# Rows turned by plain transposes; transposed gate logits from stationary gate weights, taken by VectorE

## The chip, the cores and the metric

The kernel runs on one core of a Trainium2 chip. The metric is the device time of one execution in microseconds. Three runs of the kernel before took 851.31, 851.16 and 850.79 us; the median is 851.16 us.

## What is computed

Attention runs over 4 batches of 8 heads with 576 positions and head size 64. Each head has two branches whose outputs are added: a local one (a position sees its neighbours less than 4 away) and a pooled one (q, k and v averaged over groups of 4 positions, softmax over 144 groups, result repeated 4 times). The 2304 x 512 result `x` goes through a gate:

```python
logits = x @ w_gate                      # 2304 x 8
expert_idx = np.argmax(logits, axis=1)
probs = np.exp(logits - logits.max(-1, keepdims=True))
probs /= probs.sum(-1, keepdims=True) + 1e-09
gate_w = probs[np.arange(N), expert_idx]
# the chosen expert: relu(x @ w1[e]) @ w2[e], times gate_w
```

Every token is sent to one expert of 8 (512 to 1024 to 512), and the result goes through a last dense block (512 to 2048 to 512 with a clamped square). All inputs and the output are float32.

## The kernel before, in words

The work has three stages in one program: attention (about 0 to 150 us), the experts, the dense block. Between attention and the experts VectorE works out from the logits which token goes where (the routing).

**Attention** goes over 16 head pairs `m` (4 per batch, index `j` in the batch). The first pair and the last three are written out, twelve run in a hardware loop `Fori` of three rounds with four pairs each. Each engine has its own hand-written order in its function `pair`, and semaphores hold them together. TensorE in `pair` (L1282): `turn_qk` (q and k of pair m+2 turned, L1188), `turn_local` (local probabilities turned, L1223), `turn_rows` (the finished columns of pair m-1 turned to rows, L1278), `turn_pooled` (pooled probabilities turned, L1236), `local_scores` (L1198) and `pooled_scores` (L1209) of pair m+2, then `local_values` (L1252) and `pooled_values` (L1263) of pair m. The last pair's rows are turned after everything else.

The output of a pair lies in `x_cols` as 128 columns (two heads of 64) by 576 tokens, with the columns on partitions. `turn_rows` multiplies six blocks of 96 tokens, each stationary, by `turn`, 128 x 136: the identity in its first 128 columns, the eight columns of `w_gate` of this pair behind. So one matmul gives 96 rows of `x` and this pair's share of their logits. ScalarE's `take_rows` (L710) copies both, three blocks at a time, from the PSUM banks `tr[0]` and `tr[1]` to `xb`; SyncE stores the 128 columns of each block to `x_nat` in HBM. When a batch is done, GpSimd's `sum_logits` (L569 to L573) adds the four pairs' shares into `lg`. After the last batch VectorE starts the routing at L988.

The other lines that matter here: GpSimd fills `turn` with four copies of the identity (L490) and in its `pair` pools q, normalises the probabilities (L540, L545), pools v (L553, L558) and subtracts maxima (L533), then makes the low part of one block of expert weights (L524). ScalarE takes the turned local probabilities (L715), the rows (L710), makes the pooled exponentials (L696), takes the turned pooled probabilities (L720), casts expert weights (L750) and scales the pooled output (L701). VectorE copies turned probabilities (L923), pools k (L887), sums (L909), takes reciprocals (L913, L917, L919), finds maxima (L893 to L900) and adds the pooled to the local output into `x_cols` (L929). `turn_rows` waits for both halves of L929 of its pair, and for VectorE's two copies L923 of the next pair, because it overwrites the two banks that they read. `hold` is a wait with an added count.

Of the kernel before, what the change touches and what calls it, by code (L numbers as in the profile page):

```python
# [25 lines left out]
ALU = mybir.AluOpType  # L26
# [3 lines left out]
P = 128  # L30
# [3 lines left out]
B, H, S, D = 4, 8, 576, 64  # L34
# [3 lines left out]
TQ = 96  # L38
NT = S // TQ
HT = NT // 2  # L40
# [3 lines left out]
FIRST = 5  # L44
LB = 3
CQ = 48
PC = G // CQ
LQ = 2 * NT // 3
EPS = 1e-9
PAIRS = H // 2  # L50
N_PAIRS = B * PAIRS
# [4 lines left out]
N, DM, E, F = B * S, 512, 8, 1024  # L56
# [12 lines left out]
GROUPS = TILES // GT  # L69
KFF = FF // P  # L70
SPARE = 16
PER = 4
REST = {12: (6, 0), 13: (7, 1), 14: (14, 2), 15: (15, 3)}
AT_ENDS = {1: (12,), 2: (13,), 3: (14, 15)}
# [14 lines left out]
def write_program(nc, ctx, q, k, v, w_gate, w1, w2, w_in, w_out, out, x_nat, y_rows):  # L89
# [52 lines left out]
    x_cols = sb("x_cols", [P, S])  # L142
# [6 lines left out]
    rden = [sb(f"rden{i}", [P, NB]) for i in range(2)]  # L149
    rpden = [sb(f"rpden{i}", [P, PC]) for i in range(2)]  # L150
    mask = sb("mask", [P, NB, W])
    turn = sb("turn", [P, PAIRS, P + E])
    xb = sb("xb", [TQ, NT, PAIRS, P + E])
    lg2 = sb("lg2", [TQ, NT, 2, E])
    lg = sb("lg", [TQ, TT, E])

    row_id = sb("row_id", [TQ, 1])
# [135 lines left out]
    pool_cols_done = sem("pool_cols_done")  # L293
    rows_full = sem("rows_full")
    rows_evac = sem("rows_evac")
    turn_ready = sem("turn_ready")
    x_stored = [sem(f"x_stored{j}") for j in range(PAIRS)]
    lg_step = sem("lg_step")
    lg_done = sem("lg_done")


# [56 lines left out]
    def hold(eng, which, value):  # L358

        eng.wait_ge(which, value)  # L360
        eng.sem_inc(passed, 1)
# [5 lines left out]
    def _(sp):  # L367
# [21 lines left out]
        load_qk(2, 0)  # L389
        load_v(0, 0)  # L390
        with nc.allow_non_contiguous_dma(reason="eight words per row of w_gate, once"):
            sp.dma_start(turn[:, :, P:P + E], w_gate.rearrange("(c p) e -> p c e", p=P)).then_inc(wg_loaded, 16)
        load_v4(1, 1)
        sp.wait_ge(tp_full, 6)
        load_qk(3, 1)
# [2 lines left out]
        def store_rows(b, j):  # L398
            hold(sp, rows_evac, 2 * (4 * b + j) + 4)
            sp.dma_start(x_nat.rearrange("(b t p) n -> p b t n", t=NT, p=TQ)[:, bass.ds(b, 1), :, P * j:P * j + P].rearrange("p b t n -> p (b t) n"),  # L400
                         xb[:, :, j, 0:P]).then_inc(x_stored[j], 16)

        def pair(m, i, left):
            if left >= 2:
# [65 lines left out]
    def _(pool):  # L470
# [15 lines left out]
        for i in range(2):  # L486
            pool.memset(qd[i][:, G:], 0.0).then_inc(consts_ready, 1)
            pool.memset(prob[i][:, :, W:], EPS).then_inc(consts_ready, 1)
        for c in range(PAIRS):
            pool.tensor_copy(turn[:, c, 0:P], ident[:]).then_inc(turn_ready, 1)  # L490


        pool.memset(mhalf[:], -0.5).then_inc(tables_const, 1)
# [72 lines left out]
            pool.wait_ge(q2_step, m + 1)  # L566
            pool.tensor_tensor(qd[par][:, 0:G], q2[:, :, 0], q2[:, :, 1], ALU.add).then_inc(pooled_q, 1)

        def sum_logits(b):  # L569
            pool.wait_ge(rows_evac, 2 * (4 * b + 3) + 4)  # L570
            pool.tensor_tensor(lg2[:], xb[:, :, 0:2, P:P + E], xb[:, :, 2:4, P:P + E], ALU.add).then_inc(lg_step, 1)
            pool.wait_ge(lg_step, b + 1)
            pool.tensor_tensor(lg[:, bass.ds(NT * b, NT), :], lg2[:, :, 0, :], lg2[:, :, 1, :], ALU.add).then_inc(lg_done, 1)  # L573

        def pair(m, i, k2, left):
            if left >= 2:
                pool_q(m + 2, i % 2)
# [5 lines left out]
            if left >= 2:  # L583
                subtract_max(m + 2, i % 2)

        pool.sem_inc(lg_done, 1)
        pool.sem_inc(first_lo, STG)
        pool_q(0, 0)
        subtract_max(0, 0)
# [7 lines left out]
        with pool.Fori(0, B - 1) as b:  # L597
            for i in range(1, 5):
                pair(4 * b + i, i, 2 * b + (i + 1) // 2, 2)
                first_low(PER * b + i - 1, (0, 2 * b, 2 * b + 1, NW1 + 2 * b, NW1 + 2 * b + 1)[i], i - 1)  # L600
            sum_logits(b)
        for i in range(1, 4):
            pair(4 * (B - 1) + i, i, 2 * (B - 1) + (i + 1) // 2, 3 - i)
            for k in AT_ENDS[i]:
                first_low(k, *REST[k])
        sum_logits(B - 1)


        pool.wait_ge(slot_tok_done, 1)
# [66 lines left out]
    def _(act):  # L676
# [26 lines left out]
        def take_rows(b, j, h):  # L703
            m = 4 * b + j
            if h == 0:
                act.wait_ge(x_stored[j], 16 * b + 16)
                if j == 0:
                    act.wait_ge(lg_done, b + 1)
            act.wait_ge(rows_full, 2 * m + h + 1)
            act.copy(xb[:, HT * h:HT * h + HT, j, :],  # L710
                     tr[h][0:TQ, 0:HT * (P + E)].rearrange("p (i c) -> p i c", i=HT)).then_inc(rows_evac, 1)

        def take_local(m):
            act.wait_ge(lt_full, 3 * m + 3)
# [161 lines left out]
    def _(dve):  # L876
# [34 lines left out]
        def local_reciprocals(m, par):  # L911
            dve.wait_ge(den_step, 2 * m + 2)
            dve.reciprocal(rden[par][:], den[par][:]).then_inc(rden_done, 1)  # L913

        def pooled_reciprocals(m, par):
            dve.wait_ge(pexp_done, PC * m + PC)
            dve.tensor_scalar(pden1[:], pden[par][:], EPS, None, ALU.add).then_inc(pden_step, 1)  # L917
            dve.wait_ge(pden_step, m + 1)
            dve.reciprocal(rpden[par][:], pden1[:]).then_inc(rpden_done, 1)  # L919
# [11 lines left out]
                              pool_cols[:, lo // FACTOR:hi // FACTOR].unsqueeze(2).to_broadcast([P, (hi - lo) // FACTOR, FACTOR]),  # L931
                              ALU.add).then_inc(xo_evac, 1)

        def pair(m, i, left):
            for u in range(2):
                take_local(m, u)
            if i == 0:
                pooled_reciprocals(0, 0)
                pooled_max(1, 1)
            if left == 0:  # L940
                dve.wait_ge(tables_const, 14)
                dve.tensor_copy(row_number[:], iota[:].unsqueeze(2).to_broadcast([TQ, P, TT])).then_inc(row_numbers_done, 1)
            if left >= 2:
                pool_k(m + 2, i % 2)
            if left >= 1:
                for h in range(2):
                    local_sum(m + 1, (i + 1) % 2, h)
                local_reciprocals(m + 1, (i + 1) % 2)
                pooled_reciprocals(m + 1, (i + 1) % 2)
            if left >= 2:  # L950
                bands(m + 2, i % 2)
            for h in range(2):
                add_pooled(m, h)
# [13 lines left out]
        pair(0, 0, 2)  # L967
        with dve.Fori(0, B - 1) as b:
            for i in range(1, 5):
                pair(4 * b + i, i, 2)  # L970
        for i in range(1, 4):
            pair(4 * (B - 1) + i, i, 3 - i)


        steps = [0]
# [8 lines left out]
            return a[:].unsqueeze(2).to_broadcast([TQ, TT, E])  # L984

        dve.wait_ge(row_numbers_done, 1)
        dve.wait_ge(lg_done, B + 1)
        then(dve.tensor_reduce(lmax[:], lg[:], AX, ALU.max))  # L988
        dve.tensor_tensor(shifted[:], lg[:], per_tile(lmax), ALU.subtract).then_inc(shifted_done, 1)

# [177 lines left out]
    def _(pe):  # L1168
# [70 lines left out]
        def local_values(m, par, k2):  # L1239
            pe.wait_ge(v_loaded[par], 64 * (k2 + 1))  # L1240
            for t in range(NB):
                h = t // FIRST
                if t == 0:
                    pe.wait_ge(turned_dve, 2 * m + 1)
                elif t == LB:
                    pe.wait_ge(turned_dve, 2 * m + 2)
                elif t == 2 * LB:
                    pe.wait_ge(turned_act, 3 * m + 1)
                c = t - FIRST * h
                for hh in range(2):  # L1250
                    col = t % LB * P + BQ * hh
                    e = pe.matmul(xo[h][D * hh:D * hh + D, c * BQ:(c + 1) * BQ], vw[par][:, t, D * hh:D * hh + D],  # L1252
                                  probT[t // LB][:, col:col + BQ], start=True, stop=True)
                if t in (FIRST - 1, NB - 1):
                    e.then_inc(xo_full, 1)

        def pooled_values(m, par):
# [6 lines left out]
                                  turned[:, :, BQ * hh:BQ * hh + CQ], start=(kc == 0), stop=(kc == 1))  # L1264
            e.then_inc(pool_full, 1)

        def turn_rows(m, j, last=False):
            for h in range(2):
                pe.wait_ge(xo_evac, 2 * m + h + 1)
                if not last:  # L1270
                    pe.wait_ge(turned_dve, 2 * m + 3 + h)
                elif h == 0:
                    pe.wait_ge(turned_act, 3 * m + 3)
                else:
                    pe.wait_ge(rows_evac, 2 * m + 2)
                for i in range(HT):
                    t = HT * h + i
                    e = pe.matmul(tr[h][0:TQ, i * (P + E):(i + 1) * (P + E)], x_cols[:, t * TQ:(t + 1) * TQ], turn[:, j, :],  # L1278
                                  start=True, stop=True)
                e.then_inc(rows_full, 1)  # L1280

        def pair(m, i, half_batches, ahead=True):  # L1282
            if ahead:
                turn_qk(m + 2, i % 2, half_batches + (i + 2) // 2)
            turn_local(m, i % 2, ahead)
            turn_rows(m - 1, i - 1)
            turn_pooled(m, i % 2, True)
            if ahead:
                for h in range(2):
                    local_scores(m + 2, i % 2, h)  # L1290
                pooled_scores(m + 2, i % 2)
            local_values(m, i % 2, half_batches + i // 2)
            pooled_values(m, i % 2)
# [18 lines left out]

        first_pair()
        pe.wait_ge(wg_loaded, 16)
        pe.wait_ge(turn_ready, PAIRS)
        with pe.Fori(0, B - 1) as b:
            for i in range(1, 5):
                pair(4 * b + i, i, 2 * b)
        for i in range(1, 4):
            pair(4 * (B - 1) + i, i, 2 * (B - 1), i < 2)  # L1320
        turn_rows(N_PAIRS - 1, PAIRS - 1, True)


        pe.wait_ge(tables_const, 14)
# [177 lines left out]
```

## Time and profile before

| what | value |
|---|---|
| median of three runs | 851.16 us |
| profiled execution | 852.87 us |
| its span, first to last instruction | 850.9 us |
| outside the span | 2.0 us |
| PE busy | 815.0 us (96%) |
| POOL busy | 458.4 us (54%) |
| DVE busy | 402.8 us (47%) |
| ACT busy | 305.2 us (36%) |
| mean granted TensorE clock | 0.989 |

The shares are means over three stages with different limits. The change touches the attention stage and its end alone, so the rows below are read from the first 151 us. A float32 matmul leaves two instruction records, a float32 transpose one.

### The profile page before, as it was taken

Reading aid. Unit: us, or ns where it says so; the run is one execution under the profiler, and the core shown is the slowest. Engines: PE = TensorE matmul, PEld = TensorE weight load, DVE = VectorE, ACT = ScalarE, POOL = GpSimd, SP = SyncE. Lnnn points to the kernel's source line nnn. Section 1 sums busy time; section 2 is a strip of 40 time slices with the busy share of each in tenths; the row PEclk is TensorE's granted clock in tenths of the full one; section 3 lists DMA queues with packets and bytes.
Section 4 is the critical chain, followed back from the end, with each engine's and each line's share of the span. In section 5 each row is a group of like instructions: output and inputs, shape, how many; then the busy total and the mean of one; then the engine's idle time right before and its main releaser. Section 6 shows DMA issues by size and latency. Waiting matters only on the chain.

```text
span 850.9 us, 17456 instructions
## 1 busy us (share of the span) xinstructions
PE 815.0 (96%) x5506; PEld 712.7 (84%) x5507; DVE 402.8 (47%) x745; ACT 305.2 (36%) x661; POOL 458.4 (54%) x492
## 2 busy tenths in 40 slices
PE   6999998499999999999999999999999999999995
PEld 6888887378888888888789999989989999998985
DVE  4878886746545554555452433333333232233221
ACT  4676766022343233432233323223324233323221
POOL 6999997279888557875555214214223223213222
PEclk9999999699999999999999999999999999999998
DMA  7888874276766346653441002002002001000000
GB/s 171 208 215 220 215 184 117 60 233 221 217 206 199 125 147 214 188 167 136 137 136 65 1 1 75 0 1 75 1 1 75 0 0 43 31 0 25 13 1 37
DMA packets 108454, 88.49 MB, mean 104 GB/s; under 512 B 66368, under 2 KB 80192, under 8 KB 108416
## 3 DMA queue, kind: packets, MB, share of 16 engines
q10 hardware_dynamic: 23040, 41.95, 15.8%
q1 hardware_dynamic: 81936, 34.67, 15.6%
q0 software_dynamic: 3440, 11.38, 4.0%
q8 instruction: 22, 0.36, 0.2%
q14 instruction: 16, 0.13, 0.0%
HBM read 72.87 MB, written 15.10 MB: 103 GB/s over the span
## 4 chain that ended last, share of the span: by engine, by line
PE 82%; POOL 7%; DVE 4%; issue 3%; ACT 2%; DMA 1%; POOLq 0%; SPq 0%; ACTq 0%; DVEq 0%
PE tp L1345 12%; PE tp L1347 12%; PE tp L1346 12%; PE pt L1347 5%; PE pt L1346 5%; PE pt L1345 5%; PE xo L1345 5%; PE xo L1347 5%; PE xo L1346 4%; PE sc L1346 3%; PE sc L1347 3%; PE sc L1345 3%; PE pt L1389 2%; POOL prob L540 1%; POOL v L553 1%
## 5 line engine op out<-in xcount | busy, mean ns | idle before, releaser
L650 POOL TENSOR_TENSOR act_s<-act_f,act_s 128x384 fp32r<-128x384 f32 x96 | 97.4, 1017 | 279.2 <-ACT act_s L864 279.1
L518 POOL TENSOR_TENSOR wts<-stage,wts 128x512 fp32r<-128x512 f32 x144 | 184.9, 1305 | 64.6 <-ACT wts L741 63.5
L741 ACT CAST wts<-stage 128x512 fp32r<-128x512 f32 x144 | 88.9, 621 | 195.1 <-DMA stage<-in_moe_w 90.8
L1345 PE MATMUL tp<-x2T,wts 128*128 128x384 f32 x384 | 130.8, 341 | 0.3 <-DVE act_f L1150 0.3
L862 ACT ACTIVATE clamped<-clamped,mhalf 128x384 f32<-128x384 f32 x96 | 59.2, 617 | 199.8 <-DVE clamped L1146 199.8
L1347 PE MATMUL tp<-x2T,wts 128*128 128x384 f32 x384 | 129.0, 336 | 0.0
L1346 PE MATMUL tp<-x2T,wts 128*128 128x384 f32 x384 | 128.8, 335 | 0.0
L1146 DVE TENSOR_SCALAR clamped<-tp 128x384 f32<-128x384 f32 x96 | 53.5, 557 | 149.6 <-PE tp L1347 149.6
L1150 DVE SCALAR_TENSOR_TENSOR act_f<-tp,clamped 128x384 f32<-128x384 f32 x96 | 53.5, 558 | 66.6 <-ACT clamped L862 66.6
L1347 PE MATMUL pt<-wts,act_s 128*128 128x512 f32 x192 | 75.4, 393 | 0.0
L1346 PE MATMUL pt<-wts,act_s 128*128 128x512 f32 x192 | 75.2, 392 | 0.0
L1345 PE MATMUL pt<-wts,act_s 128*128 128x512 f32 x192 | 74.7, 389 | 0.0
L1345 PEld LDWEIGHTS tp<-x2T,wts 128*128 128x128 f32 x384 | 72.2, 188 | 2.6 <-DVE act_f L1150 0.6
L1346 PEld LDWEIGHTS tp<-x2T,wts 128*128 128x128 f32 x384 | 72.2, 188 | 1.0
L1347 PEld LDWEIGHTS tp<-x2T,wts 128*128 128x128 f32 x384 | 72.1, 188 | 0.0
L864 ACT CAST act_s<-act_f 128x384 fp32r<-128x384 f32 x96 | 49.3, 513 | 59.9 <-DVE act_f L1150 59.9
L1345 PE MATMUL xo<-wts,hT 128*128 x168 | 67.7, 403 | 3.1 <-issue 2.6
L1345 PE MATMUL tp<-wts,xT 128*128 x168 | 67.3, 401 | 1.7 <-issue 0.9
L1347 PE MATMUL xo<-wts,hT 128*128 x168 | 65.8, 391 | 0.0
L1347 PE MATMUL tp<-wts,xT 128*128 x168 | 65.6, 390 | 0.0
L1346 PE MATMUL xo<-wts,hT 128*128 x168 | 65.5, 390 | 0.0
L1346 PE MATMUL tp<-wts,xT 128*128 x168 | 65.5, 390 | 0.0
(196 smaller groups left out, 1477.1 us busy)
## 6 DMA issues: line engine op xcount, KB each, us to landing
stage<-in_moe_w ACTq DMA_DIRECT2D x128, 256.0 KB, 3.0
y_rows<-xg SPq DMA_DIRECT2D x21, 260.0 KB, 3.3
x<-y_rows SPq DMA_DIRECT2D x6, 780.0 KB, 4.3
qn<-in_q SPq DMA_DIRECT2D x32, 144.0 KB, 3.6
kn<-in_k SPq DMA_DIRECT2D x32, 144.0 KB, 4.5
v<-in_v SPq DMA_DIRECT2D x16, 288.0 KB
x_nat<-xb SPq DMA_DIRECT2D x16, 288.0 KB, 3.3
stage<-in_moe_w_in ACTq DMA_DIRECT2D x16, 256.0 KB, 2.6
```

What stands on the lines that cost most here:

```text
L518: pool.tensor_tensor(wts[:, par, 1, cols], stage[:, n % STG, :], wts[:, par, 0, cols], ALU.subtract).then_inc(lo_done, 1)
L540: pool.tensor_tensor(local, local, rden[par][:, blocks].unsqueeze(2).to_broadcast([P, n, W]), ALU.mult).then_inc(norm_done, 1)
L650: pool.tensor_tensor(act_s[f % 4][:, 1, :], act_f[f % 4][:], act_s[f % 4][:, 0, :], ALU.subtract).then_inc(act_lo, 1)
L741: act.copy(wts[:, par, 0, n * CH:(n + 1) * CH], stage[:, n % STG, :]).then_inc(hi_done, 1)
L862: act.activation(clamped[f % 2][:], clamped[f % 2][:], ACT.Square, bias=mhalf[:], scale=0.5).then_inc(square_done, 1)
L864: act.copy(act_s[f % 4][:, 0, :], act_f[f % 4][:]).then_inc(act_hi, 1)
L1146: dve.tensor_scalar(clamped[f % 2][:], src, -1.0, 1.0, ALU.max, ALU.min).then_inc(clamp_done, 1)
L1150: dve.scalar_tensor_tensor(act_f[f % 4][:], src, -1.0, clamped[f % 2][:], ALU.max, ALU.add).then_inc(act_done, 1)
L1345: pe.matmul(o, stationary(0), moving(0), start=start, stop=False)
L1346: pe.matmul(o, stationary(1), moving(0), start=False, stop=False)
L1347: return pe.matmul(o, stationary(0), moving(1), start=False, stop=stop)
L1389: e = pe.transpose(hT_ps[half][:, k * P:(k + 1) * P], hs[:, kk * P:(kk + 1) * P], ident[:])
```

## The change

`turn` goes. `turn_rows` now does plain transposes of the six blocks, 96 x 128 each. The logits come from a function of their own: `gate_w` holds the eight gate columns of each pair, padded with zeros to 32. `gate_logits` multiplies them, stationary, with a third of the 576 tokens at a time; the three products go to partitions 0, 32 and 64 of bank `xo[1]`, so each uses its own 32 columns of the array. VectorE takes the 96 x 192 result into `lgT` (copy for the first pair of a batch, add for the others). `turn_logits` transposes a batch of `lgT` in two halves, and VectorE copies the 48 wanted numbers per row to `lg`. Batches 0 to 2 are turned in the last pair, batch 3 after it. GpSimd's `sum_logits` and its waits go.

```diff
-    turn = sb("turn", [P, PAIRS, P + E])
-    xb = sb("xb", [TQ, NT, PAIRS, P + E])
-    lg2 = sb("lg2", [TQ, NT, 2, E])
+    gate_w = sb("gate_w", [P, PAIRS, GW])            # GW = 32
+    xb = sb("xb", [TQ, NT, PAIRS, P])
+    lgT = sb("lgT", [3 * GW, B, LT])                 # LT = 192
...
+            sp.wait_ge(gate_w_clear, 1)
+            sp.dma_start(gate_w[:, :, 0:E], w_gate...).then_inc(wg_loaded, 16)
...
-        for c in range(PAIRS):
-            pool.tensor_copy(turn[:, c, 0:P], ident[:]).then_inc(turn_ready, 1)
+        pool.memset(gate_w[:], 0.0).then_inc(gate_w_clear, 1)
...
-        def sum_logits(b):
-            pool.wait_ge(rows_evac, 2 * (4 * b + 3) + 4)
-            pool.tensor_tensor(lg2[:], xb[:, :, 0:2, P:P + E], xb[:, :, 2:4, P:P + E], ALU.add).then_inc(lg_step, 1)
-            pool.wait_ge(lg_step, b + 1)
-            pool.tensor_tensor(lg[:, bass.ds(NT * b, NT), :], lg2[:, :, 0, :], lg2[:, :, 1, :], ALU.add).then_inc(lg_done, 1)
...
-                if j == 0:
-                    act.wait_ge(lg_done, b + 1)
...
+        def take_logits(m, b, j):                    # VectorE, between L913 and L917 of the next pair
+            into, turned = lgT[:, bass.ds(b, 1), :]..., xo[1][0:3 * GW, LG_AT:LG_AT + LT]
+            hold(dve, lgT_full, m + 1)
+            if j == 0:
+                dve.tensor_copy(into, turned).then_inc(lgT_taken, 1)
+            else:
+                dve.wait_ge(lgT_taken, m)
+                dve.tensor_tensor(into, turned, into, ALU.add).then_inc(lgT_taken, 1)
+        def take_batch(b):
+            bank = (sc[0], sc[1], pool_sc, sc[0])[b]
+            dve.wait_ge(lg_full, b + 1)
+            dve.tensor_copy(lg[:, NT * b:NT * b + NT, :]..., bank[0:TQ, 0:2 * 3 * GW]...[:, :, :, 0:E]).then_inc(lg_done, 1)
...
+                if t == FIRST and not (isinstance(m, int) and m == 0):
+                    pe.wait_ge(lgT_taken, m)         # in local_values
...
+        def gate_logits(m, j):
+            hold(pe, xo_evac, 2 * m + 2)
+            for g in range(3):
+                e = pe.matmul(xo[1][GW * g:GW * g + GW, LG_AT:LG_AT + LT], gate_w[:, j, :], x_cols[:, LT * g:LT * g + LT],
+                              start=True, stop=True)
+            e.then_inc(lgT_full, 1)
+        def turn_logits(b):
+            bank = (sc[0], sc[1], pool_sc, sc[0])[b]
+            pe.wait_ge(lgT_taken, PAIRS * b + PAIRS)
+            for c in range(2):
+                e = pe.transpose(bank[0:TQ, 3 * GW * c:3 * GW * c + 3 * GW], lgT[:, b, c * TQ:c * TQ + TQ], ident[0:3 * GW, 0:3 * GW])
+            e.then_inc(lg_full, 1)
         def turn_rows(m, j, last=False):
+            if last:
+                gate_logits(m, j)
...
-                    e = pe.matmul(tr[h][0:TQ, i * (P + E):(i + 1) * (P + E)], x_cols[:, t * TQ:(t + 1) * TQ], turn[:, j, :], ...)
+                    e = pe.transpose(tr[h][0:TQ, i * P:(i + 1) * P], x_cols[:, t * TQ:(t + 1) * TQ], ident[:])
                 e.then_inc(rows_full, 1)
+            if not last:
+                gate_logits(m, j)
...
+                for b in range(B - 1):               # last pair, after turn_local
+                    turn_logits(b)
...
         turn_rows(N_PAIRS - 1, PAIRS - 1, True)
+        pe.wait_ge(lg_done, 1)
+        turn_logits(B - 1)
```

## Rows read from the trace of the kernel before

**Rows 1.** Windows: stretch, its length, busy us (x instructions) per engine, clock, DMA.
```profile
28.40:62.00 33.60, 33.56 (x527) 29.02 (x528) 26.61 (x62) 24.21 (x78) 31.81 (x42) 1.00 0.87 214
128.50:150.20 21.70, 17.42 (x262) 15.16 (x260) 13.45 (x28) 12.90 (x39) 16.66 (x21) 1.00 0.40 106
```

**Rows 2.** Timeline of PE: start us, length us, line; first and last loop start, one pair.
```profile
28.40 1.63 PE L1278 MATMUL tp<-turn,x_cols 128*96 128x136 f32 x12
...
86.44 1.63 PE L1278 MATMUL tp<-turn,x_cols 128*96 128x136 f32 x12
87.91 0.49 PE L1236 MATMUL pt<-ident,pool_prob 128*72 128x128 f32 x3
88.24 0.49 PE L1236 MATMUL tp<-ident,pool_prob 128*72 128x128 f32 x3
88.66 1.35 PE L1198 MATMUL sc<-qk 64*64 64x72 f32 x36
89.84 0.90 PE L1209 MATMUL pt<-kd,qd 64*64 64x144 f32 x12
90.67 1.27 PE L1252 MATMUL xo<-probT,vw 72*64 72x64 f32 x36
91.77 0.66 PE L1263 MATMUL xo<-pool_probT,vd 72*64 72x144 f32 x8
92.36 0.72 PE L1188 MATMUL tp<-ident,qn 96*128 96x96 f32 x6
...
94.33 0.49 PE L1223 MATMUL pt<-ident,prob 128*72 128x128 f32 x3
94.76 1.63 PE L1278 MATMUL tp<-turn,x_cols 128*96 128x136 f32 x12
...
127.99 1.60 PE L1278 MATMUL tp<-turn,x_cols 128*96 128x136 f32 x12
```

**Rows 3.** Timeline of POOL, the same columns; a round of the loop ends.
```profile
118.92 1.27 POOL L524 TENSOR_TENSOR wts<-stage,wts 128x512 f32 x1
...
126.81 1.28 POOL L524 TENSOR_TENSOR wts<-stage,wts 128x512 f32 x1
...
128.87 0.66 POOL L565 TENSOR_TENSOR q<-qk 128x288 f32<-128x288 f32 x1
```

**Rows 4.** Timeline of all engines; in brackets the idle time before, and its releaser.
```profile
87.47 0.50 ACT L710 COPY xb<-tp 96x408 f32<-96x408 f32 x1 [0.45 <-PE tp L1278]
...
88.35 0.22 DVE L913 RECIPROCAL rden<-den 128x9 f32<-128x9 f32 x1
...
89.08 1.02 DVE L917 TENSOR_SCALAR pden<-pden 128x3 f32<-128x3 f32 x1 [0.52 <-ACT pool_prob L696]
...
94.15 1.02 DVE L923 COPY probT<-tp 72x384 f32<-72x384 f32 x2 [0.45 <-PE tp L1223]
```

**Rows 5.** Timeline of all engines, the last two pairs and the start of routing.
```profile
136.99 0.49 ACT L710 COPY xb<-tp 96x408 f32<-96x408 f32 x1 [0.59 <-PE tp L1278]
...
140.21 0.29 ACT L701 ACTIVATE pool_cols<-xo 128x144 f32<-128x144 f32 x1
...
143.99 0.47 ACT L720 COPY pool_probT<-pt 72x384 f32<-72x384 f32 x1 [0.47 <-PE pt L1236]
...
146.57 0.82 DVE L929 TENSOR_TENSOR x_cols<-xo,pool_cols 128x320 f32<-128x320 f32 x2 [2.43 <-ACT pool_cols L701]
147.11 1.40 PEld L1278 LDWEIGHTS tp<-turn,x_cols 128*96 128x96 f32 x12 [1.41 <-DVE x_cols L929]
...
149.35 0.39 POOL L571 TENSOR_TENSOR lg<-xb 96x96 f32<-96x96 f32 x1 [1.03 <-ACT xb L710]
...
150.20 0.35 DVE L988 TENSOR_REDUCE lmax<-lg 96x24 f32<-96x192 f32 x1 [2.81 <-POOL lg L573]
```

**Rows 6.** Timeline of POOL at the start of the program.
```profile
4.47 0.99 POOL L490 COPY turn<-ident 128x128 f32<-128x128 f32 x4
...
7.56 0.66 POOL L565 TENSOR_TENSOR q<-qk 128x288 f32<-128x288 f32 x1 [0.42 <-ACT qk L681]
```

More of the change, by code:

```diff
@@ L71 @@
 SPARE = 16
+GW = 32
+LT = S // 3
+LG_AT = 256
 PER = 4
@@ L295, in write_program @@
     rows_evac = sem("rows_evac")
-    turn_ready = sem("turn_ready")
+    gate_w_clear = sem("gate_w_clear")
+    lgT_full = sem("lgT_full")
+    lgT_taken = sem("lgT_taken")
+    lg_full = sem("lg_full")
     x_stored = [sem(f"x_stored{j}") for j in range(PAIRS)]
-    lg_step = sem("lg_step")
     lg_done = sem("lg_done")
@@ L391, in _ @@
         with nc.allow_non_contiguous_dma(reason="eight words per row of w_gate, once"):
-            sp.dma_start(turn[:, :, P:P + E], w_gate.rearrange("(c p) e -> p c e", p=P)).then_inc(wg_loaded, 16)
+            sp.wait_ge(gate_w_clear, 1)
+            sp.dma_start(gate_w[:, :, 0:E], w_gate.rearrange("(c p) e -> p c e", p=P)).then_inc(wg_loaded, 16)
         load_v4(1, 1)
@@ L400, in store_rows @@
             sp.dma_start(x_nat.rearrange("(b t p) n -> p b t n", t=NT, p=TQ)[:, bass.ds(b, 1), :, P * j:P * j + P].rearrange("p b t n -> p (b t) n"),
-                         xb[:, :, j, 0:P]).then_inc(x_stored[j], 16)
+                         xb[:, :, j, :]).then_inc(x_stored[j], 16)
         def pair(m, i, left):
@@ L584, in pair @@
                 subtract_max(m + 2, i % 2)
-        pool.sem_inc(lg_done, 1)
         pool.sem_inc(first_lo, STG)
@@ L600, in _ @@
                 first_low(PER * b + i - 1, (0, 2 * b, 2 * b + 1, NW1 + 2 * b, NW1 + 2 * b + 1)[i], i - 1)
-            sum_logits(b)
         for i in range(1, 4):
@@ L605, in _ @@
                 first_low(k, *REST[k])
-        sum_logits(B - 1)
         pool.wait_ge(slot_tok_done, 1)
@@ L706, in take_rows @@
                 act.wait_ge(x_stored[j], 16 * b + 16)
-                if j == 0:
-                    act.wait_ge(lg_done, b + 1)
             act.wait_ge(rows_full, 2 * m + h + 1)
             act.copy(xb[:, HT * h:HT * h + HT, j, :],
-                     tr[h][0:TQ, 0:HT * (P + E)].rearrange("p (i c) -> p i c", i=HT)).then_inc(rows_evac, 1)
+                     tr[h][0:TQ, 0:HT * P].rearrange("p (i c) -> p i c", i=HT)).then_inc(rows_evac, 1)
         def take_local(m):
@@ L932, in add_pooled, with pair @@
                               ALU.add).then_inc(xo_evac, 1)
-        def pair(m, i, left):
+        def take_logits(m, b, j):
+            into, turned = lgT[:, bass.ds(b, 1), :].rearrange("p o n -> p (o n)"), xo[1][0:3 * GW, LG_AT:LG_AT + LT]
+            hold(dve, lgT_full, m + 1)
[7 more added lines that the diff above has]
+            dve.wait_ge(lg_full, b + 1)
+            dve.tensor_copy(lg[:, NT * b:NT * b + NT, :].rearrange("p (g c) e -> p c g e", c=2),
+                            bank[0:TQ, 0:2 * 3 * GW].rearrange("p (c g e) -> p c g e", c=2, g=3)[:, :, :, 0:E]).then_inc(lg_done, 1)
+        def pair(m, i, left, b=None):
             for u in range(2):
@@ L942, in pair @@
                 dve.tensor_copy(row_number[:], iota[:].unsqueeze(2).to_broadcast([TQ, P, TT])).then_inc(row_numbers_done, 1)
+                for done in range(B - 1):
+                    take_batch(done)
             if left >= 2:
@@ L948, in pair @@
                 local_reciprocals(m + 1, (i + 1) % 2)
+            if b is not None:
+                take_logits(m - 1, b, i - 1)
+            if left >= 1:
                 pooled_reciprocals(m + 1, (i + 1) % 2)
@@ L969, in _ @@
             for i in range(1, 5):
-                pair(4 * b + i, i, 2)
+                pair(4 * b + i, i, 2, b)
         for i in range(1, 4):
-            pair(4 * (B - 1) + i, i, 3 - i)
+            pair(4 * (B - 1) + i, i, 3 - i, B - 1)
+        take_logits(N_PAIRS - 1, B - 1, PAIRS - 1)
+        take_batch(B - 1)
         steps = [0]
@@ L986, in _ @@
         dve.wait_ge(row_numbers_done, 1)
-        dve.wait_ge(lg_done, B + 1)
+        dve.wait_ge(lg_done, B)
         then(dve.tensor_reduce(lmax[:], lg[:], AX, ALU.max))
@@ L1277, in turn_rows @@
                     t = HT * h + i
-                    e = pe.matmul(tr[h][0:TQ, i * (P + E):(i + 1) * (P + E)], x_cols[:, t * TQ:(t + 1) * TQ], turn[:, j, :],
-                                  start=True, stop=True)
+                    e = pe.transpose(tr[h][0:TQ, i * P:(i + 1) * P], x_cols[:, t * TQ:(t + 1) * TQ], ident[:])
                 e.then_inc(rows_full, 1)
+            if not last:
+                gate_logits(m, j)
         def pair(m, i, half_batches, ahead=True):
@@ L1285, in pair @@
             turn_local(m, i % 2, ahead)
+            if isinstance(m, int) and m == N_PAIRS - 1:
+                pe.wait_ge(band_done, 2 * N_PAIRS)
+                pe.wait_ge(pexp_done, PC * N_PAIRS)
+                for b in range(B - 1):
+                    turn_logits(b)
             turn_rows(m - 1, i - 1)
@@ L1314, in _ @@
         pe.wait_ge(wg_loaded, 16)
-        pe.wait_ge(turn_ready, PAIRS)
         with pe.Fori(0, B - 1) as b:
```

## The prediction, made before the changed kernel was run

> **What bounds the kernel now.** I read the windows first, to see which engines are full where the change acts. In the loop TensorE is busy 33.56 of 33.60 us and GpSimd 31.81; at the end of attention neither is [rows 1]. So two limits lie close together and I measured both as a period per head pair, from the timelines.
>
> TensorE: from one L1278 to the next, 86.44 to 94.76, are 8.32 us. Its stages follow with no idle time but short steps. The twelve periods from 28.40 to 127.99 give 99.59 / 12 = 8.30 us [rows 2]. GpSimd: from L524 to L524 with no idle time between, 118.92 to 126.81, are 7.89 us. Where a batch ends, L565 comes 2.06 us after L524 instead of 1.24 (1.27 less the overlap), so `sum_logits` costs about 0.8 us and a little more in waits, 1.0 us at most [rows 3]. That makes (4 x 7.89 + 1.0) / 4 = 8.14 us per pair. GpSimd is 0.16 us short of the limit: TensorE sets the pace and GpSimd pushes it a little at times. The chain of waits runs through GpSimd in much of the loop, but a near tie gives a chain either way; the periods decide.
>
> After the loop there is a chain through every engine once a pair. Its end is: L929, then the last rows turned, copied by ScalarE, summed by GpSimd, and routing at 150.20 [rows 5].
>
> **The change, part by part.**
>
> *Transposes.* `turn_rows` takes from 86.44 to 87.91 = 1.47 us. Its twelve records are two passes for each of six matmuls, (1.63 - 0.28) / 11 = 0.12 us apart. A transpose of 128 columns leaves one record; three of them go 0.11 us apart (88.24 less 87.91, over 3) [rows 2]. So the first three blocks take 0.15 + 0.11 + 0.11, the first gap being longer after a wait (my estimate). The second half now has to wait, for its bank: VectorE's second L923 ends at 94.15 + 1.02 = 95.17 [rows 4], 0.41 us after L1278 began at 94.76 [rows 2], so with a semaphore's 0.07 it starts 0.48 after the first. Its last transpose starts 0.26 later, at 0.74.
>
> *Gate matmuls.* Before and behind them the array changes its division. Two rows price that. The last of L1236's transposes starts at 88.24 + 0.49 - 0.27 = 88.46 and L1198 begins at 88.66: 0.20 instead of 0.11. Out of divided work, L1263's last record starts at about 92.14 and L1188 at 92.36: 0.22 instead of 0.12, and the next gap is a little longer too. So 0.09 in, 0.13 out. The Trainium skill, TensorEngine Tiling (Array Packing), section Tiling Modes, says the same and it speaks against this change: changing the tiling mode drains the engine. The trace agrees with 0.09 us on each side.
>
> How long are three matmuls, six passes of 192 columns? No row has a tile of 32 columns. L1278's 136 columns take 0.12 a pass, so 192 take 0.165. One after the other the six cost 0.98 us. But L1263 has 144 columns and its eight records lie (0.66 - 0.29) / 7 = 0.053 apart, where a pass of 144 alone would need 0.12: two tiles of 64 columns run side by side, and L1209, L1252 do so too [rows 2]. If three tiles do, the stage is 2 x 0.165 = 0.33. Bounds: 0.33 and 0.98. I take 0.33, by the nearest row, L1263, which like the gate matmul uses one set of rows and splits the columns. The Trainium skill, TensorE: Matmul & The Clock Gate, Part 3, gives 2.38 times for three such tiles, not 3. That would make 0.41 us, an estimate from that page; no row here shows three tiles. By it the pair would be 0.08 longer.
>
> Sum: 0.74 + 0.20 + 0.33 + 0.13 = 1.40 us instead of 1.47. Per pair -0.07, over twelve -0.8 us. The bounds of this sum: with no wait and cheap switches 1.2, with tiles in a row 2.05.
>
> *GpSimd.* Its period falls to 7.89 us. That isn't the limit, so the gain is what it pushed: 8.30 - 8.28 (TensorE's stages summed) over twelve, 0.2 us. The four copies L490 at the start go; GpSimd idles 0.42 us before L565 anyway, waiting for ScalarE [rows 6]: nothing. The memset in their place and SyncE's wait for it are over long before SyncE comes there.
>
> *VectorE.* `take_logits`, 192 columns out of PSUM, costs about 0.35 us (two L929, 576 columns, take 0.82 [rows 5]). It stands where VectorE idles 0.52 us for the pooled exponentials, from 88.57 to 89.08 [rows 4]. The logits are ready in time: the gate matmuls end some 1.4 us after 86.44, plus 0.2 of latency, 88.1. So it is hidden in the loop. Uncovered, it would delay L917, both score maxima and `x_cols`, which have 0.45 us of slack before L923 [rows 4]. The new wait in `local_values` is for this operation, done two microseconds earlier.
>
> *ScalarE.* L710 waits 0.45 us for rows [rows 4]; the first three blocks now come 0.4 us sooner. In the loop nobody is late for it. Behind the loop it is the chain: from 136.99 ScalarE works without a break to L701 at 140.21, then x_cols, then the next rows. So -0.4 us there. One pair later the chain waits for the turned pooled probabilities at 143.99 [rows 5]. L1236 starts 0.1 to 0.15 us earlier there besides the 0.4: L701 and L929 come 0.5 us earlier in all. The six new transposes of batches 0 to 2 (0.5 us) lie in TensorE's wait for `x_cols`, and the three copies of VectorE (0.7 us) in its idle 2.43 us before L929.
>
> *The end.* Before, from the end of L929 (147.39) to routing (150.20): 2.81 us [rows 5]. After: semaphore 0.06, two passes 0.38 with a cold start, latency 0.17, `take_logits` 0.06 + 0.35, that is 1.02. The six transposes end their issue at about 1.17, beside it. Then two transposes 0.33 and a copy with its semaphores 0.3: 1.8 us. So -1.0 us.
>
> Total: -0.8 - 0.2 - 0.5 - 1.0 = -2.5 us. Routing, experts and the dense block start that much earlier and are the same work. Profiled 852.87 - 2.5 = 850.4; the median of the runs lies 1.71 below the profiled execution, so 851.16 - 2.5 = 848.7 us.
>
> **The rivals.**
>
> A. *The column tiles don't run side by side, and it is slower.* Three tiles of 32 columns want three streams of `x_cols` at once, where no row shows more than two. In a row they cost 0.65 us more a pair: -0.07 + 0.65 = +0.58, times twelve +7.0. The end keeps only 0.4 of its gain and GpSimd's 0.2 stays: +6.4, 857.6 us. Partly overlapped (a group's second pass beside the next group's first, four passes long) it is +0.33 a pair: +3.1 in the loop, -1.3 elsewhere, +1.8, 853.0 us. The point from which this case makes the kernel slower is a gate stage of 0.33 + 0.21 = 0.54 us. Against it: L1263. Chances 0.07 and 0.10.
>
> B. *The loop gives nothing.* Transposes with more latency than I give them, the page's 2.38, or costlier switches make the pair 8.28 to 8.32 again. TensorE then gains nothing, only the end does: -1.4 us, 849.8. For it: my loop gain is a difference of 0.07 between sums of 1.4. Chance 0.25.
>
> C. *The wait for the bank is not there and the switches are cheaper*: 1.25 us a stage, -0.2 a pair. Then GpSimd's 7.89 and VectorE's copies come near, and the period stops at about 8.1: -2.4 - 1.6 = -4.0, 847.2 us. Chance 0.13.
>
> **How the numbers follow.** My forecast has 0.45: 848.7 us, on its own 847.8 to 849.7. About 0.2% (1.7 us) is what a measurement tells from no change here, so under 849.5 counts as faster and over 852.9 as slower. Faster: 0.13 of C, 0.40 of the forecast, 0.05 of B: 0.58. Same: 0.05, 0.20 of B and 0.03 of A's half-way case, 0.28. Slower: the rest of A, 0.14. The range leaves out A's far case and the far edge of C: 846.8 to 853.2.
>
> **What would show each step.** L1278 with six records instead of twelve; the new matmuls of 32 columns, six records in three close starts twice (right) or evenly spaced 0.16 us apart (A). The step from the first transpose of rows to L1236: 1.40 us. L1278 to L1278: 8.22 us, 12 times; 8.3 is B. L710's idle before it gone in the loop. VectorE's wait before L917 shorter by 0.35. From the end of L929 to L988 1.8 us. I would be wrong if the new VectorE operation waits for the gate matmuls and `x_cols` comes late by it, or if the pair's period is over 8.3.

## The result

The changed kernel takes 851.18 us in the median of 20 runs, the kernel before 852.43 us in 20 runs on the same chips. The ratio is 0.9985, with a 95% interval of 0.9979 to 0.9992. That is 1.3 us less (0.7 to 1.8), and I had forecast 2.5. The absolute time missed by another 1.3 us, because the three runs of before that the prediction started from (851.16) lay that much under its later median.

| | before | after |
|---|---|---|
| profiled execution, us | 852.87 | 852.14 |
| span | 850.9 | 850.3 |
| first rows turned in the loop, `turn_rows` of the first pair | 28.40 | 28.21 |
| the same, start of the thirteenth | 127.99 | 127.06 |
| end of the last x_cols (L929, now L923) | 147.39 | 145.89 |
| start of routing (L988, now L1004) | 150.20 | 148.91 |
| mean granted TensorE clock | 0.989 | 0.985 |

Up to the last `x_cols` the kernel is 1.50 us earlier. Then it loses 0.2 us of that, where I had it win 1.0. The rest of the prediction's sum can be read in the profile after.

Timeline of TensorE in the kernel after: the first pass of the loop, one whole pair, and the thirteenth (start us, length us, line). `turn_rows` is L1312 now, the gate matmuls L1288, the turned pooled probabilities L1252.

```profile
28.21 1.00 PE L1312 MATMUL tp<-ident,x_cols 128*96 128x128 f32 x6
...
36.45 1.00 PE L1312 MATMUL tp<-ident,x_cols 128*96 128x128 f32 x6
37.37 0.53 PE L1288 MATMUL xo<-x_cols,gate_w 128*32 128x192 f32 x6
37.83 0.52 PE L1252 MATMUL pt<-ident,pool_prob 128*72 128x128 f32 x3
...
127.06 0.97 PE L1312 MATMUL tp<-ident,x_cols 128*96 128x128 f32 x6
```

Six records of turned rows instead of twelve [rows 2]. From L1312 to L1252 are 1.38 us, predicted 1.40, before 1.47. The six transposes and the change into divided work take 0.92 of them (predicted 0.94), the gate stage with the change back 0.46 (predicted 0.46). The six gate records span 0.53 us and one lasts 0.35 (the median of all 96), so the last starts 0.18 after the first. In windows of 0.02 us three of them are under way from 37.40, and all six from 37.56: three start together, then three more one pass later. Twelve periods are 98.85 us, 8.24 each, against 8.30.

The same kernel's ScalarE and VectorE in one pair, from the timeline of all engines (idle time before an instruction would stand in brackets behind it):

```profile
127.65 0.47 ACT L704 COPY xb<-tp 96x384 f32<-96x384 f32 x1
...
128.87 0.21 DVE L907 RECIPROCAL rden<-den 128x9 f32<-128x9 f32 x1
129.00 0.35 DVE L932 COPY lgT<-xo 96x192 f32<-96x192 f32 x1
129.28 0.70 DVE L911 TENSOR_SCALAR pden<-pden 128x3 f32<-128x3 f32 x1
```

The wait for rows before L704 and VectorE's wait before L911 are gone [rows 4]; `take_logits` costs 0.35 us and lies in the latter. Both as predicted.

Now the end of attention, again all engines of the kernel after:

```profile
145.07 0.82 DVE L923 TENSOR_TENSOR x_cols<-xo,pool_cols 128x320 f32<-128x320 f32 x2 [1.87 <-ACT pool_cols L697]
...
146.04 0.76 PE L1288 MATMUL xo<-x_cols,gate_w 128*32 128x192 f32 x6 [1.54 <-DVE x_cols L923]
...
146.74 1.51 PE L1312 MATMUL tp<-ident,x_cols 128*96 128x128 f32 x6
146.96 0.35 DVE L935 TENSOR_TENSOR lgT<-xo,lgT 96x192 f32<-96x192 f32 x1 [1.06 <-PE xo L1288]
...
148.04 0.53 PE L1296 MATMUL sc<-ident,lgT 96*96 96x96 f32 x2
148.61 0.20 DVE L940 COPY lg<-sc 96x48 f32<-96x48 f32 x1 [1.30 <-PE sc L1296]
148.91 0.35 DVE L1004 TENSOR_REDUCE lmax<-lg 96x24 f32<-96x192 f32 x1
```

L1288 spans 0.76 us where it spanned 0.53 in the loop, and the six transposes 1.51 instead of 1.00 (0.86 at full clock in this place, below). The windows of the same kernel say why. Behind each stretch stand its length, the busy time of PE, PEld, DVE, ACT and POOL with their counts, and then the granted clock, the DMA share and GB/s:

```profile
144.00:146.00 2.00, 0.50 (x10) 0.23 (x4) 0.82 (x2) 0.97 (x3) 1.66 (x2) 1.00 0.55 142
146.00:147.00 1.00, 0.96 (x8) 0.44 (x9) 0.04 (x1) 0.00 (x0) 0.82 (x1) 0.60 0.04 11
147.00:149.00 2.00, 1.57 (x8) 1.20 (x6) 0.60 (x3) 0.95 (x2) 0.00 (x0) 0.50 0.00 0
```

TensorE's clock went from 2.4 to 1.2 GHz at 146.2 us, when it had done 0.50 us of work in 2.00. Nearly all that is left of attention ran at that clock. The same windows of the kernel before, whose clock fell 7 us later, behind its last rows:

```profile
147.00:149.00 2.00, 1.63 (x12) 1.40 (x12) 0.39 (x2) 0.71 (x2) 1.32 (x2) 1.00 0.19 53
149.00:152.00 3.00, 0.00 (x0) 0.00 (x0) 1.67 (x5) 0.64 (x2) 0.67 (x2) 1.00 0.39 98
152.00:156.00 4.00, 0.34 (x2) 0.17 (x2) 3.68 (x12) 0.00 (x0) 0.00 (x0) 0.70 0.30 22
```

So the theory to test: the loop gained what was forecast, and the gain at the end was eaten by a clock that fell earlier. Rivals: the new chain from `x_cols` to the logits is simply longer than I counted; or the gate tiles, GpSimd or a waiting engine work otherwise than the sum assumed, and it came right by accident.

### The profile page after: what moved, and what is told of

It reads as the page before. It is cut to its first block, busy times and chain, and to the rows that moved or that the text cites. A ratio compares the mean times of both kernels' runs of the same rounds, so it can differ in the third digit from the quotient of the medians.

```text
span 850.3 us, 17504 instructions
## 1 busy us (share of the span) xinstructions
PE 813.9 (96%) x5514; PEld 700.7 (82%) x5515; DVE 405.9 (48%) x765; ACT 304.5 (36%) x661; POOL 455.5 (54%) x481
## 4 chain that ended last, share of the span: by engine, by line
PE 85%; POOL 7%; DVE 3%; issue 2%; DMA 1%; ACT 1%; SPq 0%; ACTq 0%; DVEq 0%; POOLq 0%
PE tp L1386 11%; PE tp L1388 11%; PE tp L1387 11%; PE pt L1388 5%; PE pt L1387 5%; PE pt L1386 5%; POOL wts L523 4%; PE xo L1386 4%; PE xo L1388 4%; PE xo L1387 4%; PE sc L1387 3%; PE sc L1388 3%; PE sc L1386 3%; PE sc L1214 2%; POOL xg L611 2%
```

## The experiments

**The changed kernel again** (no edit), as the control on the same chips, twice.

> The changed kernel itself, for its profile and time on the same chip as its variants. Loop period per pair 8.24 us and L923 of the last pair 1.5 us earlier than before, whatever the clock does. My theory of the missing gain (the granted clock had fallen to 1.2 GHz by the last gate matmuls) expects the stretch from the end of the last L923 to the start of routing to be 3.0 us where the clock is at half there and 1.8 to 1.9 us where it is not. The rival (the new chain is simply that long) expects 3.0 us whatever the clock. Time against before: 0.9985, as measured, -0.7 to -1.8 us.

852.21 us against 852.50 for before, ratio 0.9987 (0.9976 to 0.9997). In its profile the clock was at half from 146.1 us and the end took 2.93 us (145.70 to 148.63).

> The changed kernel once more, beside the next two on one chip. Clock theory: low clock from 146 us, 0.9985 of before.

851.53 us against 852.47, ratio 0.9989 (0.9980 to 0.9998). My expectation of the clock was wrong for the execution that was profiled, and that made it the best test of all. VectorE and TensorE of that profile, and its windows:

```profile
145.04 0.82 DVE L923 TENSOR_TENSOR x_cols<-xo,pool_cols 128x320 f32<-128x320 f32 x2 [1.88 <-ACT pool_cols L697]
...
147.87 0.35 DVE L1004 TENSOR_REDUCE lmax<-lg 96x24 f32<-96x192 f32 x1
```
```profile
146.46 0.86 PE L1312 MATMUL tp<-ident,x_cols 128*96 128x128 f32 x6
147.19 0.34 PE L1296 MATMUL sc<-ident,lgT 96*96 96x96 f32 x2
```
```profile
146.00:147.00 1.00, 1.00 (x11) 0.69 (x12) 0.31 (x1) 0.00 (x0) 0.80 (x1) 1.00 0.03 9
147.00:149.00 2.00, 0.53 (x5) 0.24 (x3) 1.30 (x6) 1.21 (x3) 0.00 (x0) 0.69 0.04 10
```

The same program, but here the clock fell at 147.8 us, when TensorE was done. The end took 2.01 us (145.86 to 147.87) and the span was 848.2 us, 2.7 less than before's. The chain is not simply long.

Of this kernel's twelve executions on this chip, the four with a mean clock of 0.988 took 849.85 to 850.75 us, the five with 0.984 or 0.985 took 851.43 to 853.64, the three with 0.986 took 850.27 to 851.92. Over all 43 executions of the changed kernel the ten at 0.987 or more have a median of 850.2 us and the twenty at 0.985 or less 852.1. But each group is 3 us wide, and one execution at 0.986 took 849.20: the clock isn't all that moves the time. A mean clock of 0.986 or less had 33 of those 43, and 5 of 52 of the kernel before that were run beside the variants. The mean is over the whole execution. In profiles it goes with the length of the stretch at half clock behind attention: 20.5 us where the mean is 0.985, 17.1 in this profile (0.988), 13.6 in the one of before (0.989).

**Spare transposes keep the clock**, in the changed kernel, twice. `keep_clock(bank, n)` is a function that both kernels have: it transposes the identity `n` times into a bank that nobody reads at that time.

```diff
+        pe.wait_ge(lg_done, B - 1)
+        keep_clock(sc[1], 12)                  # 12 transposes of the identity
         turn_rows(N_PAIRS - 1, PAIRS - 1, True)
-        pe.wait_ge(lg_done, 1)                 # covered by the wait above
```

> The changed kernel with 12 spare transposes on TensorE in its wait before the last gate matmuls (144.3 to 146.0 us). Clock theory: the granted clock stays at full speed to the end of attention, the records of the last gate matmuls and transposes are as long as in the loop (0.35 and 0.27 us), and from the end of the last L923 to routing it is 1.9 us instead of 3.02; in time about 1.1 us less than the changed kernel in executions whose clock had fallen, 0.5 to 1.1 less in the median. Rival, the chain is simply long: still 3.0 us, no gain. Second rival: the later float work (ranks, placing tokens) gets the low clock anyway, so nothing more than 1.1.

Timeline of this kernel at the end:

```profile
143.95 1.53 PE L1188 MATMUL sc<-ident 128*128 128x128 f32 x12
...
144.59 0.82 DVE L923 TENSOR_TENSOR x_cols<-xo,pool_cols 128x320 f32<-128x320 f32 x2 [1.88 <-ACT pool_cols L697]
...
145.56 0.53 PE L1288 MATMUL xo<-x_cols,gate_w 128*32 128x192 f32 x6
...
147.39 0.35 DVE L1004 TENSOR_REDUCE lmax<-lg 96x24 f32<-96x192 f32 x1
```

And its window at the end:

```profile
145.40:147.40 2.00, 1.56 (x15) 0.97 (x14) 0.59 (x4) 0.76 (x2) 0.97 (x1) 1.00 0.08 21
```

The clock stays at 2.4 GHz (it fell at 151.0), the gate matmuls span 0.53 us as in the loop, and the end takes 1.98 us (145.41 to 147.39). The median is 850.81 us where the changed kernel beside it has 852.21; against before 0.9976 (0.9965 to 0.9986).

> The changed kernel with the 12 spare transposes, beside the kernel that it was made from, to size what the early fall of the clock costs in time: the profiles showed 1.05 us at the end of attention and 0.3 to 0.4 us from there to the experts, so 1.4 us less than the changed kernel in median, 0.9970 of before (this is what my prediction amounts to). If the cause of the missing gain were elsewhere: 0.9985 like the changed kernel.

850.20 us, the changed kernel beside it 851.53; against before 0.9968 (0.9955 to 0.9981). Both times 1.3 to 1.4 us less than the changed kernel, and 0.24% to 0.32% less than before: 2.0 to 2.7 us, where my sum had 2.5. The gain on the changed kernel is clear of the scatter but not sharp: the means of the 13 executions with spare transposes and of the 23 without, on one chip, differ by 1.2 us, with a 95% interval of 0.5 to 1.9. In the profile of this second run the clock fell at 153.1 us and the end took 1.97.

**The same spare work in the kernel before**, to see whether it is worth something by itself.

```diff
+        pe.wait_ge(band_done, 2 * N_PAIRS)
+        keep_clock(sc[1], 10)
         turn_rows(N_PAIRS - 1, PAIRS - 1, True)
```

> The kernel before with 10 spare transposes on TensorE in the same place, its wait before the last rows (146.0 to 147.1 us). Theory: in the profile of before the clock was full there until 153.6, so nothing to win at that place: the stretch from the last L929 to routing stays 2.8 us and the time is within 0.1% of before. Rival (the spare transposes are worth something by themselves, in either kernel): 0.5 to 1 us faster.

0.9999 (0.9990 to 1.0008). VectorE at its end:

```profile
146.67 0.82 DVE L929 TENSOR_TENSOR x_cols<-xo,pool_cols 128x320 f32<-128x320 f32 x2 [2.43 <-ACT pool_cols L701]
150.30 0.35 DVE L988 TENSOR_REDUCE lmax<-lg 96x24 f32<-96x192 f32 x1 [2.81 <-POOL lg L573]
```

2.81 us from 147.49, as before. Here, where the clock was full to 153.4 us with the spare transposes and to 153.6 without, they win nothing.

**Full-width gate weights**, the same sums without column tiles.

```diff
-    gate_w = sb("gate_w", [P, PAIRS, GW])
+    gate_w = sb("gate_w", [P, PAIRS, 5 * GW])  # weights in the third GW, zeros else
...
-                e = pe.matmul(xo[1][GW * g:GW * g + GW, LG_AT:LG_AT + LT], gate_w[:, j, :], ..., start=True, stop=True)
+                e = pe.matmul(xo[1][0:3 * GW, LG_AT:LG_AT + LT], gate_w[:, j, (2 - g) * GW:(5 - g) * GW], ..., start=(g == 0), stop=(g == 2))
```

> The same sums without column tiles: the gate weights stand in 96 stationary columns, 8 of them and zeros else, at another place for each third of the tokens, and the three products are added up in PSUM. So the three matmuls cannot run side by side, and the array does not change its division. If the tiles did run side by side in the changed kernel, the gate stage goes from 0.46 us to 6 x 0.165 = 0.98 us, less one change each way (0.09 and 0.09): stage 1.38 to about 1.75 us, period 8.24 to 8.6 us, the twelve periods +4.5 us. If the tiles ran one after the other: no change of the period, or 0.2 less.

```profile
27.95 1.00 PE L1312 MATMUL tp<-ident,x_cols 128*96 128x128 f32 x6
...
88.36 1.00 PE L1312 MATMUL tp<-ident,x_cols 128*96 128x128 f32 x6
89.19 1.14 PE L1288 MATMUL xo<-x_cols,gate_w 128*96 128x192 f32 x6
90.17 0.49 PE L1252 MATMUL pt<-ident,pool_prob 128*72 128x128 f32 x3
...
131.51 0.97 PE L1312 MATMUL tp<-ident,x_cols 128*96 128x128 f32 x6
```

The gate stage takes 0.98 us instead of 0.46, the period is 8.63 us, and the one timed run took 856.1 us, 3.5 more than the median of before beside it (852.60, highest 854.06). The three tiles did run side by side in the changed kernel; without that the change would be a loss, as in my rival A.

**A gate stage in one pair of four.**

```diff
         def gate_logits(m, j):
+            if j:
+                return
```

(VectorE's take and the counts of the waits follow.)

> The changed kernel with gate matmuls and VectorE's take for the first pair of each batch alone. Left out: the gate logits of the other 384 columns, so tokens go to other experts and only the attention stage is read. In the pairs without a gate stage TensorE has 0.74 + 0.11 = 0.85 us from the first transpose of rows to the turned pooled probabilities instead of 1.38: its sum falls to 7.7 us, under GpSimd's 7.89. If GpSimd is the next limit, three of four periods are 7.9 to 8.0 us and the mean 8.0; if another cycle of waits holds 8.2, the gate stage cost nothing in the changed kernel either.

TensorE of a pair with the stage and one without:

```profile
90.74 1.00 PE L1316 MATMUL tp<-ident,x_cols 128*96 128x128 f32 x6
91.67 0.53 PE L1292 MATMUL xo<-x_cols,gate_w 128*32 128x192 f32 x6
92.12 0.52 PE L1254 MATMUL pt<-ident,pool_prob 128*72 128x128 f32 x3
...
98.97 1.00 PE L1316 MATMUL tp<-ident,x_cols 128*96 128x128 f32 x6
99.80 0.49 PE L1254 MATMUL pt<-ident,pool_prob 128*72 128x128 f32 x3
```

And GpSimd of the same kernel, one pair:

```profile
90.25 1.29 POOL L529 TENSOR_TENSOR wts<-stage,wts 128x512 f32 x1
...
98.16 1.27 POOL L529 TENSOR_TENSOR wts<-stage,wts 128x512 f32 x1
```

From rows to pooled probabilities 0.83 us without and 1.38 with: the gate stage costs 0.55 us on TensorE's path. The mean period is 7.90 us, which is GpSimd's own (90.25 to 98.16 is 7.91). So the loop was TensorE's, and GpSimd's 7.89 is the next limit, 0.35 under it. It doesn't hold every pair: the twelve periods are 8.23 with the stage and 7.67 to 8.10 without, where GpSimd is at times behind and at times not. TensorE alone would give a mean of 7.81 (8.23 and three times 7.67, over four).

**GpSimd's sums kept.**

```diff
+        def spare_sums(b):                      # after every batch, on spare data
+            pool.wait_ge(rows_evac, 2 * (4 * b + 3) + 4)
+            pool.tensor_tensor(lgs[:], mask[0:TQ, 0:NT, 0:2 * E], mask[0:TQ, 0:NT, 2 * E:4 * E], ALU.add)...
+            pool.tensor_tensor(lgu[:], lgs[:, :, 0:E], lgs[:, :, E:2 * E], ALU.add)...
```

> The changed kernel with two additions of the old sizes (96x96 and 96x48) on GpSimd at the end of every batch, on spare data, with the old wait for the last rows. By my prediction GpSimd's share of the gain is 0.2 us: period 8.237 to 8.25 us. If GpSimd did hold the kernel before, the period goes back to 8.28 or 8.30 us. After the last batch the sums are beside the new chain and cost nothing.

```profile
27.98 1.00 PE L1324 MATMUL tp<-ident,x_cols 128*96 128x128 f32 x6
...
126.83 0.97 PE L1324 MATMUL tp<-ident,x_cols 128*96 128x128 f32 x6
```

98.85 us for twelve, 8.24 each: nothing. The median of before beside it was 852.60, its one run 852.12. My 0.2 us for GpSimd can't be seen here. But this run leaves out one part of the old arrangement: there ScalarE waited for the sums at the start of a batch. In the loop of before this wait held it up once, by its timeline:

```profile
95.82 0.50 ACT L710 COPY xb<-tp 96x408 f32<-96x408 f32 x1 [0.48 <-POOL lg L573]
```

The pair in which this lies has the longest period of that loop, 8.37 us (94.76 to 103.13), and 8.42 in the profile of before with spare transposes; the changed kernel has 8.23 there, and so has this run. So up to 0.14 us of the loop's gain may come from that wait. No run tests it alone.

**The gate matmuls first in every pair.**

```diff
-            if last:
-                gate_logits(m, j)
+            gate_logits(m, j)
             for h in range(2):
                 pe.wait_ge(xo_evac, 2 * m + h + 1)
...
-            if not last:
-                gate_logits(m, j)
```

> The changed kernel with the gate matmuls ahead of the transposes of rows in every pair. The gate matmuls need x_cols alone, ready 1 us earlier, while the transposes wait for VectorE's two copies. If these waits are what keeps the stage at 1.38 us, the gate fills them: stage 1.15 to 1.2 us, period 8.0 to 8.05 instead of 8.24, in all 2 to 2.8 us less than the changed kernel. Rival: GpSimd (7.89 a pair) with its waits, or the later rows (0.5 us later for ScalarE), hold the period at 8.2: no gain.

```profile
84.42 0.53 PE L1288 MATMUL xo<-x_cols,gate_w 128*32 128x192 f32 x6
84.88 0.86 PE L1311 MATMUL tp<-ident,x_cols 128*96 128x128 f32 x6
85.58 0.49 PE L1252 MATMUL pt<-ident,pool_prob 128*72 128x128 f32 x3
86.03 0.52 PE L1252 MATMUL tp<-ident,pool_prob 128*72 128x128 f32 x3
```

The stage takes 1.16 us instead of 1.38, as expected; VectorE's copies no longer hold up the transposes. Part of it is given back: the second group of L1252 starts 0.45 us after the first, where 0.33 is its pace, and the profile puts its wait down to ScalarE's copy of the first rows. The period is 8.11 us, not the 8.0 to 8.05 that I expected. The median of five executions is 848.69 us, 0.9952 (0.9938 to 0.9966) of before, and 3.5 us less than the changed kernel beside it, more than the 2 to 2.8 expected. Twelve periods give 1.5 of that. In its profile the last `x_cols` end at 143.44 us, and the clock was full to 145.6, so the end took 2.02 us: again the short end goes with the full clock, here with no spare work. How much of the 3.5 us is the clock no run separates.

**Both** (the gate first, and 12 spare transposes ahead of the last rows, each as its diff above), and then **the clock kept through the routing as well**, with more spare transposes behind the last logits and behind the ranks:

```diff
+        keep_clock(pt[1], 22)
...
+        keep_clock(pt[1], 54)
```

> Both edits: the gate matmuls first in every pair, and the 12 spare transposes before the last ones. With the gate first alone the period was 8.11 us, from the end of the last L923 to routing 2.02 us, and the time 0.9952 of before. The profiled clock of that one fell just behind the end (145.6 us), so its profile has little to win here. If executions differ in when the clock falls, the spare transposes win up to 1.1 us in those where it falls earlier: 0.994 to 0.995 of before. If nothing is left to win there: 0.9952 again.

848.33 us, 0.9954 (0.9942 to 0.9967). Not to be told from the gate first alone.

> Gate first, 12 spare transposes before the last gate matmuls, and 22 and 54 more while VectorE works out the routing (145 to 148 and 149 to 155 us, on a bank that nobody uses then). If the half clock costs what TensorE works on the path of the routing, the placing of tokens (24 matmuls, 2.45 us at half clock) takes 1.3 to 1.5 us, the ranks 0.2 less, and the first expert starts 1.3 to 1.8 us earlier than in the kernel with 12 alone: 0.9935 of before. Rival: these small matmuls are bound by something else than the clock, or the experts wait for weights anyway (the load starts behind the routing): 0.995 as before.

847.51 us, 0.9940 (0.9927 to 0.9953), the fastest of the kernels that do the whole work, and its interval overlaps that of the one before. Its windows, and the placing of the tokens in them:

```profile
150.00:155.00 5.00, 5.00 (x47) 4.87 (x45) 4.52 (x17) 0.00 (x0) 0.00 (x0) 1.00 0.24 15
155.00:160.00 5.00, 3.60 (x34) 3.29 (x34) 3.95 (x14) 0.00 (x0) 0.80 (x1) 0.99 0.02 3
```
```profile
155.94 2.46 PE L1374 MATMUL sc<-at_slot_id,at_row 96*128 96x50 bf16 x24 [0.83 <-DVE at_row L1046]
```

The clock was full to 159.9 us, and the 24 matmuls took 2.46 us; the same in the kernel with 12 spare transposes alone, at half clock:

```profile
155.37 2.45 PE L1372 MATMUL sc<-at_slot_id,at_row 96*128 96x50 bf16 x24 [6.72 <-DVE at_row L1046]
```

The expectation of 1.3 to 1.5 us failed and the rival holds: these matmuls aren't bound by the array's clock. The first expert did not start earlier either: 19.54 us behind the start of routing (145.88 to 165.42), against 19.55 in the kernel with 12 alone.

## Why the prediction was right and wrong

**Right: what bounds the loop.** TensorE's 8.30 us a pair against GpSimd's 7.89. The kernel with a gate stage in one pair of four fell to a mean of 7.90, where TensorE alone would have given 7.81.

**Right: the sum of the stage.** 1.40 predicted, 1.38 measured, on three column tiles side by side, which no row had shown (0.33 us; one after the other at full width, the gate stage takes 0.98), and on the changes of the array's division around them, priced from tiles of 64. Both parts came right by themselves, 0.92 and 0.46 us, so no error hid another. The period fell by 0.06, predicted 0.07.

**Right: what is hidden.** VectorE's `take_logits` (0.35 us) lies in the old wait; ScalarE's waits for rows are gone; no cost of the three early batches' logits shows; the pairs behind the loop brought 0.57 us, predicted 0.5.

**In part luck: 1.50 us at the last `x_cols`, predicted 1.5.** The loop gave 0.74 us, where the sum had 1.0 (0.8 and GpSimd's 0.2). Another 0.19 was there before the first rows of the loop, and that start moves by itself: 28.21, 28.03 and 28.17 us in the three profiles of the changed kernel, 27.71 and 28.86 in the two with spare transposes.

**Not shown: GpSimd's 0.2 us.** With additions of the old size put back the period did not move; ScalarE's wait for them, left out there, goes with one period 0.14 us longer.

**Wrong: "the end".** I had put 1.8 us from the end of the last `x_cols` to routing, and a gain of 1.0 us. It was 3.02 us, a loss of 0.2. Two things are in the 1.2 us between. The sum itself was 0.2 short: where the clock stays at 2.4 GHz the same chain takes 2.01 (third profile of the changed kernel) and 1.98 us (spare transposes). There the first gate matmul starts 0.15 us behind the last `x_cols`, where I had 0.06, and the two transposes of the logits at 1.30 instead of 1.17. The other 1.0 us is the clock: TensorE's terms were taken from rows at full clock, with no case for the half. It is most of the 1.3 to 1.4 us by which the spare transposes beat the changed kernel in both comparisons.

The step behind it, that routing, experts and the dense block start that much earlier and are the same work, missed the clock too. The ranks are two matmuls of the routing, and the placing of tokens comes next on TensorE. In the kernel after:

```profile
151.90 0.36 PE L1368 MATMUL sc<-onehot,before_b 96*96 96x192 bf16 x1 [3.33 <-DVE onehot L1010]
...
159.15 2.46 PE L1374 MATMUL sc<-at_slot_id,at_row 96*128 96x50 bf16 x24 [6.72 <-DVE at_row L1046]
```

From one start to the other are 7.25, 7.25 and 7.26 us in the three profiles of the changed kernel, all with the half clock at the ranks, and 7.07, 7.07 and 7.05 in before and in the two with spare transposes, with the full one: another 0.2 us. What is left of the difference I can't show, for the time from there to the experts differs by more between profiles of the same kernel.

The profile of before had the sign: its clock fell at 153.6 us (0.70 in the window from 152 to 156, above), soon behind attention, in a stretch where TensorE was waiting more and more [rows 5], and the change moved work of TensorE out of the loop and put a new step of it at the very end, on the path.

The clock gate is described in the Trainium skill, TensorE: Matmul & The Clock Gate, Part 1: the half rate is the default and sustained activity releases it, and where the change of rate falls differs from execution to execution. The trace agrees: the clock fell at 146.2, 146.1 and 147.8 us in three executions of the changed kernel, at 151.0 and 153.1 in two with spare transposes, and in these five it was back to full between 164 and 167. Why it falls before the end in two of three profiles of the changed kernel, and by the mean clock in more of its executions than of before's, was not settled. The idle 1.54 us before the gate matmuls is not new (1.14 us before), and filling it moved the fall; less activity in the loop itself, six records for twelve, may play a part. No run was made for that. One profile bears on it: the kernel with full-width gate weights, whose gate stage is 0.52 us longer in every pair, had the full clock to 157.2 us, past its start of routing at 154.21. It is a single execution.

## What to carry to other kernels

A stage of TensorE on the path near the end of a busy phase can be as slow as the granted clock there makes it: read the clock's row for the windows around it before taking durations from the loop, and if the engine waits ahead of it, fill that wait with spare work (here 12 transposes of 1.53 us in all, which gained 1.3 to 1.4). Narrow stationary operands side by side pay even with two changes of the array's division around them (0.55 us of TensorE's path against 0.98), and a step that needs fewer inputs belongs ahead of one that waits for more (0.12 us a pair). When two executions of one kernel differ by 1 or 2 us, look whether the clock fell in a different place; it explained 1.0 us at the end here, and not all of the scatter.

## What the runs showed of the hardware

- Three float32 matmuls with 32 stationary columns each ran side by side: six passes of 192 columns and the change back to the undivided array took 0.46 us, the whole gate stage with both changes 0.55 us of TensorE's path (1.38 less 0.83).
- Float32 transposes were enough to keep the clock at 2.4 GHz: in the last kernel TensorE did 78 of them from 145.21 to 155.11 us, besides two bf16 matmuls and one pause of 0.93 us, at a granted clock of 1.00. With 12 spare ones alone the clock had fallen at 148.6.
- Twenty-four bf16 matmuls of 50 moving columns, each with its own 128 stationary columns, took 2.46 us at 2.4 GHz and 2.45 us at 1.2 GHz.
- From the ranks' matmuls to the placing of tokens it took 7.05 to 7.07 us in three profiles with the full clock at the ranks and 7.25 or 7.26 in three with the half.
